# Moving the weight splits and half the token blend of a three-stage kernel into its last expert step, with one gather slot, an earlier projection and a reordered first mix half

## The chip, the cores and the metric

One core of one Trainium2 chip runs the whole program. The metric is the device time of one execution in microseconds (us), lower is better. The kernel before takes 581.48 us (median of 3 runs, 580.53 to 581.87).

## The reference, cut to what matters

```python
# 1: attention with a hash mask; q, k, v are (2, 8, 768, 64), proj is (64, 6)
q_bucket, k_bucket = hash of the signs of q @ proj, k @ proj
scores = where(q_bucket == k_bucket, q @ k.T / 8, -1e9)
x = softmax(scores) @ v                      # (2, 768, 512) over all heads
# 2: four experts, two of them chosen for each token
logits = x @ w_gate                          # gate from the two best, a softmax over them
for e in range(4):
    a = softmax(causal((x @ wq[e]) @ (x @ wk[e]).T / 8))
    out += gate[e] * (a @ (x @ wv[e]) @ wo[e])
# 3: channel mix; x_prev is x moved by one token
xk = mu_k * x + (1 - mu_k) * x_prev
xr = mu_r * x + (1 - mu_r) * x_prev
v  = relu(xk @ w_k) ** 2 @ w_v               # w_k is (512, 1024), w_v is (1024, 512)
out = sigmoid(xr @ w_r) * v                  # w_r is (512, 512)
```

## The kernel before, in words

TensorE (PE) multiplies in fp32 by three products of split operands: every matrix is kept as a rounded high part (made by ScalarE, ACT) and the low part that is left (made by VectorE, DVE), so each weight and each activation costs one ACT and one DVE operation before PE may read it. PSUM holds two pairs of banks `score[0]`, `score[1]` (each with a second bank that is free for most tiles), `turned[0..1]`, `side` and `mixed`.

**Experts.** Steps g = -1 to 4 (`LAST` = 4). Steps 0 to 3 each score one pair of experts of one sequence, in 12 slots: slots 0 to 5 are the six query tiles of the first expert, 6 to 11 those of the second. A tile with number t in its head has (t+1)*128 key columns. In a slot, each engine walks the same written-out order: projection of queries and keys (`project`, L1056, 12 matmuls of 384 columns for half of the tokens), the spread of the reciprocal sums (`spread_rinv`, L1077, slots 3 and 4; ACT copies it at L1223), the score tile (`score_tile`, L1086), the minimum on DVE (L1340), the exponential on ACT (L1241), the transposes of the tile two slots back (`turn`, L1106; first half copied by ACT at L1226, second half by DVE at L1343), the weighted sum of the values of the step before (`weigh`, L1118, called the gather below) and a spare product (`fill_spare`, L1146), which uses the score bank that a short tile leaves free. Spares are V (values and gate logits, 12 matmuls of 260 columns, copied by ACT at L1247) and O (output projection of 128 channels and half of the tokens, 6 matmuls of 384 columns, copied into `xT` by DVE at L1389). A new spare waits until the last one in the same bank has been copied. The last step has no scores: it turns the last two tiles, gathers, spreads, stores `y` (L1336 multiply on DVE, L1233 high part on ACT, L1348 low part on DVE) and makes the eight O products of the second sequence in slots 7 to 14. The queue of SyncE (SP) copies projected keys between partitions: `e_lo_done` releases two DMAs, and their landing two more (L987 to L992); a head's first score waits for all four.

**Lots.** The weights of the mix come as 20 lots of 128x512 through a ring of four raw buffers (`RING`): lots 0 to 7 are w_k, 8 to 11 w_r, 12 to 19 w_v. A lot is loaded (SP, L999), its high part made by ACT (L1260) and its low part by DVE (L1366); the load of lot n is issued when the low part of lot n-4 is done. `LOT_AT` says in which step and slot lots 0 to 11 are split.

**Blend.** The mixed tokens of the first half of the first sequence (`m_h00`, `m_l00`) are made in four pieces c during the expert stage: ACT scales (L1268, `NOW_AT`), DVE adds the earlier token (L1374), and one slot later (`BLEND_AT`) ACT makes the high part (L1273) and DVE the low part (L1379). PE then needs two groups of k ahead of the next stage (`early_group`, L1169): the first in slot 5 of the last step, the second at its end.

**Mix.** Steps p = 0 to 3, each for half of a sequence: eight groups f of k (12 matmuls of 384 columns each; ACT relu L1594 and high part L1600, DVE square L1643 and low part L1649), three r tiles (12 matmuls of 512 columns; ACT exponential L1607, DVE add 1 L1656 and reciprocal L1658) and three v tiles (24 matmuls; DVE multiplies, L1663). The blend of the next step's tokens is made in the slots f of steps 1 and 2, but in step 0 those slots hold the step's own second blend and lots, and the eight blends for step 1 stand behind the r tiles on ACT and DVE (`r_extras`): three behind each v tile. PE waits in step 1 for the fourth of them before its first k group (L1528), and its r tile g waits for the exponential of r tile g-2 (L1552).

## Time and profile before

| what | value |
|---|---|
| median of 3 runs | 581.48 us |
| lowest, highest | 580.53, 581.87 us |
| the profiled execution, whole | 580.78 us |
| its span, first to last instruction | 579.0 us |
| granted TensorE clock, mean share of full | 0.991 |
| attention | start to about 244 us |
| experts | about 244 to 407 us |
| channel mix | about 407 us to the end |

The profiled execution spends 1.8 us outside its span and lies 0.7 us below the median. A row of the timeline gives the start in us from the start of the span, the length in us, the engine (PE is the matrix array, PEld its weight load, SPq the queue of SyncE), the line of kernel.py, the operation, what it writes and reads, its shape and how many in a row; in square brackets the idle time of the engine before it and what ended that. Matmuls overlap: a matmul of 384 columns is shown with 0.34 us, and the next one starts 0.17 us after it.

### The profile page before, as it was taken

To read this page: it belongs to the slowest core of one execution; us is meant where nothing else is said; L and a number is where in the kernel's file an instruction comes from. 1 tells how busy PE (TensorE), PEld (TensorE's weight loads), DVE (VectorE), ACT (ScalarE), POOL (GpSimd) and SP (SyncE) were. 2 spreads that over 40 slices of the span, in tenths; PEclk is the share of its full clock that TensorE was granted. 3 is DMA by queue.
4 is the path that set the end of the run, shared out by engine and by line. 5 is a ranking of instruction groups with operands and counts; after the bars stand their busy time and mean duration, and the time that the engine had idled before them with its cause. 6 is when DMAs were issued, how large, how long until landed. Compare 5 with 4: busy or idle time off the path is not lost. (4 is left out here: it accounts for less than half of the span.)

```text
span 579.0 us, 9796 instructions
## 1 busy us (share of the span) xinstructions
PE 546.3 (94%) x3328; PEld 435.5 (75%) x3328; DVE 381.1 (66%) x790; ACT 342.2 (59%) x733; POOL 30.7 (5%) x48
## 2 busy tenths in 40 slices
PE   6899999999999999979999999769998989999997
PEld 5667777777767777579778878538986968988986
DVE  2887777777777777604654355647787894793482
ACT  2798787888888777615685645644653760650420
POOL 2000000000000000100131001010100000000000
PEclk9999999999999999999999999989999989999999
DMA  6654545353635360222232522103120001001001
GB/s 178 170 146 120 139 112 138 104 155 86 161 80 161 80 179 1 75 54 55 54 64 48 128 55 56 54 20 108 38 74 37 19 1 37 18 2 37 18 1 54
DMA packets 25619, 45.18 MB, mean 78 GB/s; under 512 B 4080, under 2 KB 11760, under 8 KB 25456
## 3 DMA queue, kind: packets, MB, share of 16 engines
q1 hardware_dynamic: 25184, 43.94, 28.7%
q10 hardware_dynamic: 400, 0.79, 0.6%
q8 instruction: 21, 0.34, 0.3%
q14 instruction: 14, 0.11, 0.1%
HBM read 17.97 MB, written 4.72 MB: 39 GB/s over the span
## 5 line engine op out<-in xcount | busy, mean ns | idle before, releaser
L699 DVE TENSOR_REDUCE smin<-score 128x1 f32<-128x768 f32 x96 | 91.9, 957 | 40.9 <-PE score L521 36.3
L614 ACT ACTIVATE prob<-score,sbias,ssc 128x768 f32<-128x768 f32 x96 | 95.4, 993 | 11.2 <-DVE sbias L702 8.5
L628 ACT COPY probT<-turned 128x384 f32<-128x384 f32 x144 | 63.8, 478 | 35.7 <-PE turned L533 35.6
L533 PE MATMUL turned<-ident,prob 128*128 128x128 f32 x576 | 78.7, 272 | 0.7 <-ACT probT L628 0.6
L520 PE MATMUL score<-arena 128*128 128x384 f32 x192 | 74.1, 386 | 4.8 <-ACT prob L614 3.1
L533 PEld LDWEIGHTS turned<-ident,prob 128*128 128x128 f32 x576 | 68.4, 140 | 5.4 <-issue 1.7
L553 PE MATMUL mixed<-probT,v_nat 128*64 128x384 f32 x360 | 68.0, 499 | 0.0
L521 PE MATMUL score<-arena 128*128 128x384 f32 x192 | 64.8, 337 | 0.0
L520 PEld LDWEIGHTS score<-arena 128*128 128x128 f32 x192 | 36.0, 188 | 31.7 <-issue 26.8
L1241 ACT ACTIVATE e_prob<-score,e_smin 128x128 f32<-128x128 f32 (+5 forms) x48 | 30.5, 636 | 23.3 <-DVE e_smin L1340 21.2
L1340 DVE TENSOR_REDUCE e_smin<-score 128x1 f32<-128x128 f32 (+5 forms) x48 | 29.6, 619 | 21.2 <-PE score L1103 21.2
L1594 ACT ACTIVATE relu<-score 128x384 f32<-128x384 f32 x32 | 15.6, 487 | 42.1 <-PE score L1521 38.8
L1658 DVE RECIPROCAL res<-res 128x512 f32<-128x512 f32 x12 | 40.2, 3353 | 0.4
L553 PEld LDWEIGHTS mixed<-probT,v_nat 128*64 128x64 f32 x360 | 21.8, 136 | 23.7 <-issue 23.7
L521 PEld LDWEIGHTS score<-arena 128*128 128x128 f32 x192 | 36.3, 189 | 0.0
L1115 PE MATMUL turned<-ident,e_prob 128*128 128x128 f32 x168 | 28.5, 283 | 6.2 <-ACT e_pT L1226 3.3
L1521 PE MATMUL score<-m_h,arena 128*128 128x384 f32 x128 | 32.6, 335 | 1.8 <-DVE m_l L1635 1.8
L1521 PE MATMUL score<-early,arena 128*128 128x384 f32 x168 | 29.5, 335 | 0.8 <-PEq L766 0.8
L1521 PEld LDWEIGHTS score<-early,arena 128*128 128x128 f32 x168 | 29.1, 188 | 1.2 <-issue 1.1
L1226 ACT COPY e_pT<-turned 128x384 f32<-128x384 f32 (+2 forms) x48 | 20.5, 426 | 15.2 <-PE turned L1115 15.0
L1100 PE MATMUL score<-early 128*128 128x512 f32 (+2 forms) x64 | 23.5, 368 | 5.7 <-DMA early<-early 3.2
L719 DVE COPY probT<-turned 128x384 f32<-128x384 f32 x48 | 26.5, 551 | 0.6 <-PE turned L533 0.6
(164 smaller groups left out, 1068.6 us busy)
## 6 DMA issues: line engine op xcount, KB each, us to landing
arena<-arena SPq DMA_DIRECT2D x45, 192.0 KB, 3.3
arena<-early SPq DMA_DIRECT2D x32, 192.0 KB, 3.5
early<-early SPq DMA_DIRECT2D x32, 192.0 KB, 3.0
qk<-in_qT_dram SPq DMA_DIRECT2D x16, 192.0 KB, 3.3
v_nat<-in_v_dram SPq DMA_DIRECT2D x8, 384.0 KB, 3.3
out_dram<-res SPq DMA_DIRECT2D x12, 256.0 KB, 2.0
qk<-in_kT_dram SPq DMA_DIRECT2D x15, 192.0 KB, 3.7
mlp_raw<-in_w_k_dram SPq DMA_DIRECT2D x8, 256.0 KB, 3.1
```

Of the source, the lines that this page charges most:

```text
L520: pe.matmul(o, qhl[h][:, w], khh[h][:, cols(n)], start=True, stop=False)
L521: ins = pe.matmul(o, qm[h][:, w], klm[h][:, cols(n)], start=False, stop=True)
L533: ins = pe.transpose(turned[half][:, j * P:(j + 1) * P], prob[s % 2][:, half, j * P:(j + 1) * P], ident[:, :])
L553: ins = pe.matmul(mix_bank(p, half)[hh * D:(hh + 1) * D, 0:HALF], v_nat[pp][:, hh, j, :], probT[pp][hh][:, j, cols(half)], start=(j == 0), ...
L614: act.activation(prob[s % 2][:, :, :], score[s % 2][:, :, 0:HALF], ACT.Exp, bias=sbias[:, s % 2, :], scale=ssc[:, s % 2, :], accum_out=ssu ...
L628: act.copy(*turned_copy(p, s, half)).then_inc(probT_act, 1)
L699: dve.tensor_reduce(smin[:, b, :], score[b][:, :, 0:HALF], AX.XY, ALU.min).then_inc(min_ready, 1)
L1115: ins = pe.transpose(turned[a][:, j * P:(j + 1) * P], e_prob[u % 2][:, kt * P:(kt + 1) * P], ident[:, :])
L1241: act.activation(e_prob[s % 2][:, 0:n], flat(s % 2)[:, 0:n], ACT.Exp, bias=e_smin[:, s % 2, :], scale=-1.0, accum_out=e_ssum[g % 2][:, h, ...
L1340: dve.tensor_reduce(e_smin[:, s % 2, :], flat(s % 2)[:, 0:n], AX.X, ALU.min).then_inc(e_min, 1)
L1521: ins = pe.matmul(o, a, b, start=(first and n == 3 * len(pairs) - 1), stop=(last and n == 0))
L1658: dve.reciprocal(res[:, t, :], res[:, t, :]).then_inc(sig_done, 1)
```

## The change

1. `PROJECT` goes, `TOGETHER = [(0, 0)]` comes: in step 0 both halves of the second head's projection stand in slot 0, ahead of the score tile, where the second half stood in slot 1. Elsewhere nothing moves.
2. Step -1 makes four V products (slots 6 to 9) in place of three, step 0 two (slots 1 and 2) in place of three.
3. The gather for the second half of queries stands whole in slot 8 (half in 8, half in 10 before), and in the last step whole in slot 2 (2 and 3 before).
4. No lot is split in step 3 any more (four were). In the last step they stand in slots 3, 4, 7 (two), 8, 9 (two) and 10 to 14.
5. Blend pieces 2 and 3 move from slots 8 and 9 of step 3 to slots 0 and 1 of the last step, with their second parts one slot later.
6. Of the eight O products of the last step ACT copies those with odd m, in its order ahead of the lots; DVE copies the others behind the lots.
7. In step 0 of the mix, ACT and DVE go r0, four lots, r1, v0, four blends, v1, four blends, r2, v2; the blends are interleaved: the next piece's first part stands ahead of a piece's second part. Other mix steps keep r, r, r, v, v, v. PE's own order in the mix is the same.

```diff
@@ experts: what stands in which slot
-            PROJECT = [(0, range(DC)), (1, range(DC))]
-            WEIGH = {2: [(0, j) for j in range(HT)], 8: [(1, j) for j in range(HT)], 10: [(1, j) for j in range(HT, NT)]}
+            TOGETHER = [(0, 0)]
+            WEIGH = {2: [(0, j) for j in range(HT)], 8: [(1, j) for j in range(NT)]}
-            WEIGH_LAST = {0: [(0, j) for j in range(HT)], 2: [(1, j) for j in range(HT)], 3: [(1, j) for j in range(HT, NT)]}
+            WEIGH_LAST = {0: [(0, j) for j in range(HT)], 2: [(1, j) for j in range(NT)]}
...
-                if ph > 1 or t >= len(PROJECT) or not e_scores_in(g + ph):
-                    return None
-                n, chunks = PROJECT[t]
-                return ph, 1 - ph, n, chunks, chunks[-1] == DC - 1
+                if ph > 1 or t > 1 or not e_scores_in(g + ph) or (t == 1 and (g, s - 1) in TOGETHER):
+                    return []
+                return [(ph, 1 - ph, n) for n in ((0, 1) if (g, s) in TOGETHER else (t,))]
...
-            LOT_AT = {(LAST - 1, 3): 0, (LAST - 1, 4): 1, (LAST - 1, 5): 2, (LAST - 1, 11): 3,
-                      **{(LAST, 7 + n): 4 + n for n in range(LOT_V - 4)}}
-            NOW_AT = {(LAST - 1, NT + c): c for c in range(DC)}
+            LOT_AT = {(LAST, 3): [0], (LAST, 4): [1], (LAST, 7): [2, 3], (LAST, 8): [4], (LAST, 9): [5, 6],
+                      **{(LAST, 10 + n): [7 + n] for n in range(LOT_V - 7)}}
+            NOW_AT = {(LAST - 1, NT): 0, (LAST - 1, NT + 1): 1, (LAST, 0): 2, (LAST, 1): 3}
...
-                    return dict(zip(slots(g), V[:HT]))
+                    return dict(zip(slots(g), V[:4]))
                 if g == 0:
-                    return dict(zip(range(1, 1 + HT), V[HT:]))
+                    return dict(zip(range(1, 3), V[4:]))
...
+            def kept_by_act(g, c):
+                return g == LAST and c[2] % 2 == 1
@@ ACT, experts
+                        if c and c[0] == "O" and kept_by_act(g, c):
+                            a, m = c[1:]
+                            act.wait_ge(spare_filled, c_spare(g, c))
+                            act.copy(xT[:, (g // 2 - 1) * DC + m, 1 + a * HALF:1 + (a + 1) * HALF],
+                                     score[s % 2][:, 1, 0:HALF]).then_inc(out_kept_act, 1)
@@ DVE, experts
-                        if c and c[0] == "O":
+                        if c and c[0] == "O" and not kept_by_act(g, c):
@@ mix, ACT and DVE behind the eight groups of k
+            def behind(p):
+                if p > 0:
+                    return [("r", t) for t in range(OT)] + [("v", t) for t in range(OT)]
+                ahead = [m for m in mix_list(0) if m[0] == 1]
+                return [("r", 0), ("lots", list(range(LOT_PACE[FC], LOTS))), ("r", 1), ("v", 0), ("mixes", ahead[:DC]),
+                        ("v", 1), ("mixes", ahead[DC:]), ("r", 2), ("v", 2)]
...
+                        elif kind == "mixes":
+                            add_before(p, what[0], i)
+                            for m, following in zip(what, what[1:] + [None]):
+                                if following:
+                                    add_before(p, following, i)
+                                mix_rest(p, m, i)
```

PE from step -1 to slot 1 of step 0; `score<-wvg` is a V product's matmul (the last three rows of one stand first), `side` and `mixed` the two halves of a projection, `score<-early` a score tile. Before:

```order
L1036 MATMUL side<-arena 128x384 x12
L1100 MATMUL score<-early 128x256
L1101 MATMUL score<-early 128x256
L1103 MATMUL score<-later,identb 128x128
L1036 MATMUL mixed<-arena 128x384 x12
L1100 MATMUL score<-early 128x256
L1101 MATMUL score<-early 128x256
L1103 MATMUL score<-later,identb 128x128
```

The same place in the change (its line numbers are 4 or 5 higher), from the last rows of the fourth V product on:

```order
L1041 MATMUL score<-wvg_h,arena 128x260 x2
L1041 MATMUL score<-wvg_l,arena 128x260
L1041 MATMUL side<-arena 128x384 x12
L1041 MATMUL mixed<-arena 128x384 x12
L1104 MATMUL score<-early 128x256
L1105 MATMUL score<-early 128x256
L1107 MATMUL score<-later,identb 128x128
L1104 MATMUL score<-early 128x256
```

The second half of the projection and one more V product now stand ahead of the first score tile.

DVE at the head of the last expert step's O products; `arena<-mlp_raw` is the low part of a lot, `xT<-score` an O copy. Before:

```order
L1336 TENSOR_TENSOR y_f<-mixed,e_rinv_b 128x384
L1348 TENSOR_TENSOR y_l<-y_f,y_h 128x384
L1336 TENSOR_TENSOR y_f<-score,e_rinv_b 128x384
L1348 TENSOR_TENSOR y_l<-y_f,y_h 128x384
L1366 TENSOR_TENSOR arena<-mlp_raw,arena 128x4x128
L1389 COPY xT<-score 128x384
L1366 TENSOR_TENSOR arena<-mlp_raw,arena 128x4x128
L1389 COPY xT<-score 128x384
```

In the change:

```order
L1366 TENSOR_TENSOR arena<-mlp_raw,arena 128x4x128 x2
L1340 TENSOR_TENSOR y_f<-mixed,e_rinv_b 128x384
L1352 TENSOR_TENSOR y_l<-y_f,y_h 128x384
L1340 TENSOR_TENSOR y_f<-score,e_rinv_b 128x384
L1352 TENSOR_TENSOR y_l<-y_f,y_h 128x384
L1366 TENSOR_TENSOR arena<-mlp_raw,arena 128x4x128 x2
L1391 COPY xT<-score 128x384
L1366 TENSOR_TENSOR arena<-mlp_raw,arena 128x4x128 x3
L1391 COPY xT<-score 128x384
```

Two lots now stand ahead of the first `y`, two ahead of the first O copy and three ahead of the second.

DVE in step 0 of the mix, behind the lots; `both` is a blend's add, `m_l` its low part, `res<-res` with RECIPROCAL an r tile, `res<-side,res` and `res<-mixed,res` the v tiles. Before:

```order
L1656 TENSOR_SCALAR res<-res 128x512
L1658 RECIPROCAL res<-res 128x512
L1656 TENSOR_SCALAR res<-res 128x512
L1658 RECIPROCAL res<-res 128x512
L1663 TENSOR_TENSOR res<-side,res 128x512
L1628 SCALAR_TENSOR_TENSOR both<-xT,one_mu,now 128x384
L1635 TENSOR_TENSOR m_l<-both,m_h 128x384
L1628 SCALAR_TENSOR_TENSOR both<-xT,one_mu,now 128x384
```

In the change:

```order
L1663 TENSOR_SCALAR res<-res 128x512
L1665 RECIPROCAL res<-res 128x512
L1669 TENSOR_TENSOR res<-side,res 128x512
L1636 SCALAR_TENSOR_TENSOR both<-xT,one_mu,now 128x384 x2
L1643 TENSOR_TENSOR m_l<-both,m_h 128x384
L1636 SCALAR_TENSOR_TENSOR both<-xT,one_mu,now 128x384
L1643 TENSOR_TENSOR m_l<-both,m_h 128x384
L1636 SCALAR_TENSOR_TENSOR both<-xT,one_mu,now 128x384
```

The third r tile has moved from ahead of the eight blends to behind them, and two adds stand ahead of the first low part.

## Rows read from the trace of the kernel before

**Rows 1.** Timeline of PE, end of step -1 and start of step 0.

```profile
252.16 2.25 PE L1036 MATMUL side<-arena 128*128 128x384 f32 x12
257.63 0.38 PE L1100 MATMUL score<-early 128*128 128x256 f32 x1 [3.23 <-DMA early<-early]
...
258.01 3.90 PE L1036 MATMUL mixed<-arena 128*128 128x384 f32 x12
...
262.02 0.48 PE L1036 MATMUL score<-wvg_h,arena 128*128 128x260 f32 x2
...
263.55 0.34 PE L1100 MATMUL score<-early 128*128 128x384 f32 x1
```

**Rows 2.** Timeline of SyncE's queue, the first head's copies.

```profile
250.57 0.47 SPq L988 DMA_DIRECT2D early<-early  x1
...
254.60 0.60 SPq L992 DMA_DIRECT2D early<-early  x1
```

**Rows 3.** Stretches: from:to, length, busy us (count) by engine, granted clock, DMA.

```profile
258.13:261.54 3.41, 3.41 (x12) 3.41 (x12) 0.29 (x1) 0.46 (x2) 0.00 (x0) 0.50 0.00 0
...
384.42:387.83 3.41, 3.41 (x18) 2.12 (x14) 1.52 (x5) 1.31 (x4) 1.50 (x2) 0.50 0.27 81
...
473.17:476.58 3.41, 3.41 (x9) 2.67 (x9) 3.38 (x3) 0.00 (x0) 0.00 (x0) 0.50 0.00 0
```

**Rows 4.** Groups of PE, 345 to 408 us: busy, mean ns, idle before, releasers.

```profile
L1036 PE MATMUL score<-y_h,wo_h 128*128 128x384 f32 x28 | 10.3, 366 | 0.4 <-DVE xT L1389 0.3
L1115 PE MATMUL turned<-ident,e_prob 128*128 128x128 f32 x57 | 10.2, 295 | 5.8 <-ACT e_pT L1226 3.1 <-DVE e_pT L1343 2.7
...
L1100 PE MATMUL score<-early 128*128 128x256 f32 (+2 forms) x18 | 6.7, 372 | 1.7 <-ACT e_prob L1241 1.1 <-DVE xT L1389 0.7
...
L1140 PE MATMUL score<-e_pT,vg 128*64 128x384 f32 (+2 forms) x24 | 3.7, 440 | 0.7 <-DVE e_pT L1343 0.7
```

**Rows 5.** Groups of ACT and DVE, 345 to 408 us, same view.

```profile
L1241 ACT ACTIVATE e_prob<-score,e_smin 128x768 f32<-128x768 f32 (+5 forms) x13 | 8.5, 654 | 9.0 <-DVE e_smin L1340 7.7 <-PE turned L1115 1.2
...
L1389 DVE COPY xT<-score 128x384 f32<-128x384 f32 x14 | 7.7, 552 | 2.4 <-PE score L1036 2.4
...
L1260 ACT CAST arena<-mlp_raw 128x512 fp32r<-128x512 f32 x12 | 7.1, 615 | 3.7 <-DMA mlp_raw<-in_w_r_dram 3.7
...
L1366 DVE TENSOR_TENSOR arena<-mlp_raw,arena 128x512 fp32r<-128x512 f32 x8 | 5.5, 688 | 4.5 <-ACT arena L1260 4.5
```

**Rows 6.** Timeline of PE, LAST: tile 10, first spread, first early group.

```profile
382.04 0.52 PE L1115 MATMUL turned<-ident,e_prob 128*128 128x128 f32 x3 [2.21 <-ACT e_pT L1226]
...
390.84 0.55 PE L1082 MATMUL side<-ident,e_rinv_w 128*128 128x128 f32 x3
...
393.07 2.33 PE L1036 MATMUL score<-early,arena 128*128 128x384 f32 x12
```

**Rows 7.** Loads of the lots (L999), from issue to landing.

```profile
DMA to landing us min/median/max: 2.6/2.7/3.2
```

**Rows 8.** Timeline of PE in the mix, its three waits.

```profile
440.10 0.50 PE L1521 MATMUL side<-wv_h,sq_h 128*128 128x512 f32 x1 [0.30 <-DVE res L1663]
447.60 0.62 PE L1521 MATMUL score<-m_h,arena 128*128 128x384 f32 x2 [1.77 <-DVE m_l L1635]
...
472.41 0.50 PE L1521 MATMUL turned<-arena,m_h 128*128 128x512 f32 x1 [2.42 <-ACT res L1607]
```

**Rows 9.** Timeline of DVE in the mix, steps 0 and 1.

```profile
432.48 3.35 DVE L1658 RECIPROCAL res<-res 128x512 f32<-128x512 f32 x1
...
441.73 0.62 DVE L1628 SCALAR_TENSOR_TENSOR both<-xT,one_mu,now 128x384 f32<-128x384 f32 x1
...
443.52 0.62 DVE L1628 SCALAR_TENSOR_TENSOR both<-xT,one_mu,now 128x384 f32<-128x384 f32 x1
...
455.08 0.55 DVE L1643 TENSOR_TENSOR sq<-relu 128x384 f32<-128x384 f32 x1
...
457.24 0.55 DVE L1643 TENSOR_TENSOR sq<-relu 128x384 f32<-128x384 f32 x1
```

More of the change, by code:

```diff
@@ L891, in sides_of @@
                 for s in slots(g):
-                    pr = projects(g, s)
-                    if pr and pr[4]:
-                        got.append(("T", pr[1], pr[2]))
+                    got += [("T", h, n) for _, h, n in projects(g, s)]
                     if s in r_at(g):
@@ L1054, in wait_mixed, with project @@
                         pe.wait_ge(y_stored, c_half(*stored[-1]))
-                def project(g, s):
-                    ahead, h, n, chunks, last = projects(g, s)
+                def project(g, s, ahead, h, n):
                     pair = g + ahead
@@ L1066, in project @@
                         wait_mixed(g, s)
-                    for c in chunks:
+                    for c in range(DC):
                         if ahead and pair == 2 and n == 0 and c < DC - 1:
@@ L1321, in _ @@
                     for s in slots(g):
-                        pr = projects(g, s)
-                        if pr and pr[4]:
-                            h, n = pr[1:3]
+                        for _, h, n in projects(g, s):
                             dve.wait_ge(e_hi, c_prep(g, (h, n)))
@@ L1453, in extras @@
                 return [("mix", mix_list(p)[f])] if p < G - 1 else []
-            def r_extras(p, t):
-                if p == 0:
-                    got = [("lot", n) for n in range(LOT_PACE[FC + t], LOT_PACE[FC + t + 1])] if t < OT else []
-                    ahead = [m for m in mix_list(0) if m[0] == 1]
-                    return got + [("mix", m) for m in ahead[3 * (t - OT):3 * (t - OT + 1)] if t >= OT]
-                return []
+            def behind(p):
[4 more added lines that the diff above has]
+                        ("v", 1), ("mixes", ahead[DC:]), ("r", 2), ("v", 2)]
             def per_half(pick, by=1):
@@ L1602, in step @@
                             split_lot(what) if kind == "lot" else mix(p, what, i)
-                    for t in range(2 * OT):
-                        if t < OT:
-                            act.wait_ge(r_filled, d_t(p, t, i))
-                            act.wait_ge(res_free[t], i * 32 + 16 * (1 + p))
-                            act.activation(res[:, t, :], r_bank[(p * OT + t) % 2][:, 0:DM], ACT.Exp, scale=-1.0).then_inc(sig_exp, 1)
-                        for kind, what in r_extras(p, t):
-                            if kind == "mix":
-                                take_now(p, what, i)
-                            split_lot(what) if kind == "lot" else mix(p, what, i)
+                    for kind, what in behind(p):
+                        if kind == "r":
+                            act.wait_ge(r_filled, d_t(p, what, i))
+                            act.wait_ge(res_free[what], i * 32 + 16 * (1 + p))
+                            act.activation(res[:, what, :], r_bank[(p * OT + what) % 2][:, 0:DM], ACT.Exp,
+                                           scale=-1.0).then_inc(sig_exp, 1)
+                        elif kind == "lots":
+                            for n in what:
+                                split_lot(n)
+                        elif kind == "mixes":
+                            take_now(p, what[0], i)
+                            for m, following in zip(what, what[1:] + [None]):
+                                if following:
+                                    take_now(p, following, i)
+                                mix(p, m, i)
                 run_halves(act, step)
@@ L1651, in step @@
                             split_lot(what) if kind == "lot" else mix_rest(p, what, i)
[L1652 to L1670 removed]
+                    for kind, what in behind(p):
+                        if kind == "r":
+                            dve.wait_ge(sig_exp, d_t(p, what, i))
+                            dve.tensor_scalar(res[:, what, :], res[:, what, :], 1.0, None, ALU.add).then_inc(sig_den, 1)
+                            dve.wait_ge(sig_den, d_t(p, what, i))
+                            dve.reciprocal(res[:, what, :], res[:, what, :]).then_inc(sig_done, 1)
+                        elif kind == "v":
+                            dve.wait_ge(v_filled, d_t(p, what, i))
+                            dve.wait_ge(sig_done, d_t(p, what, i))
+                            dve.tensor_tensor(res[:, what, :], v_bank[(p * OT + what) % 2][:, 0:DM], res[:, what, :],
+                                              ALU.mult).then_inc(res_done, 1)
+                        elif kind == "lots":
+                            for n in what:
+                                split_lot(n)
+                        elif kind == "mixes":
+                            add_before(p, what[0], i)
+                            for m, following in zip(what, what[1:] + [None]):
+                                if following:
+                                    add_before(p, following, i)
+                                mix_rest(p, m, i)
```

60 lines of the change are left out of this document (20 added, 40 removed).

## The prediction, made before the change was run

> **What bounds the kernel now.** I read the page first (PE is busy nearly throughout), so time can be won only where PE waits, where its clock is low, or by less PE work; then the stretches with granted clock, the PE groups by window, and the timelines of PE and of the engine that ends each of its waits. The reader is to see four things.
>
> Start of step 0 of the experts: PE ends a projection half at 254.4, and the first score stands still until 257.63 for the landing of the copies between partitions [rows 1]. The queue issued the first copy at 250.57 and the last at 254.60 [rows 2], when PE had only just stopped: a latency that only other PE work can cover. Behind it the clock is at half, 1.2 of 2.4 GHz [rows 3], and the next 12 matmuls take 3.90 where the same 12 took 2.25 just before [rows 1].
>
> From 345 to 408 (steps 3 and LAST) PE idles 5.8 + 1.7 + 0.7 + 0.4 = 8.6 us, nearly all before transposes and scores, for ACT's and DVE's exponentials and copies [rows 4]. ACT and DVE are not full there; they wait for each other [rows 5], and lots and blends lengthen that chain. A second stretch of half clock lies here [rows 3].
>
> In the mix PE waits three times: 0.30 for the product of the first v tile, 1.77 for the fourth blend, 2.42 for the exponential of step 1's first r tile, and behind the last a third stretch of half clock [rows 8, 3]. Elsewhere in the mix it waits for nothing, so what is won is kept to the end.
>
> A wait costs more than its idle time: at full overlap a matmul of 384 columns follows after 0.17 though it is shown with 0.34, so each restart loses some 0.17. And a low-clock stretch of 3.41 holds 1.7 of full-speed work, so costs up to 1.7 (1.65 at the first, 3.90 - 2.25).
>
> **Head of step 0 (parts 1, 2 of the change).** Ahead of the first score now stand one V product, 263.55 - 262.02 = 1.53 [rows 1], and the second half of the projection, about 2.15 net of overlap. 254.3 + 1.5 + 2.1 = 257.9, against 257.63 for the landing: the wait is covered almost exactly. Nothing that issues the copies moves: their low parts were done by 250.57. Won: 3.23 of wait with its restart, 3.4, and 1.65 of clock, 5.0. Given back: the first minimum on DVE now stands behind the second half's low part, so the exponentials of tiles 0 and 1 come close to when PE wants their banks; following ACT and DVE slot by slot I find 0.1 to 0.6 of new waits in slots 2 to 5. The second head's copies are issued 4 us sooner, and its first score is 4.4 sooner, so that stays covered. Taken: **-4.5**. Ends: -3.3 (only the wait goes) and -5.1.
>
> **One gather in slot 8 (part 3).** Same matmuls in one run: one restart fewer in steps 1 to 3 and LAST, at most 0.17 each. Slots 9 to 11 keep only scores and transposes, about 3.4 of PE work, against ACT's exponentials and copies; step 0 has no gather at all there and PE loses only some 0.5 in its slots 9 to 11. In step 2 the gate arithmetic stands on DVE in slot 10, worth 0.3. For steps 1 and 2: **0**, ends -0.4 and +0.9.
>
> **Step 3 and LAST (parts 3 to 6).** Step 3 loses four lots (ACT 4 x 0.615, DVE 4 x 0.688 [rows 5]) and two of its four blends. I redid both engines' order by hand with the durations of rows 5, starting from 357. Waits that stay in step 3: three of about 0.25 in slots 6 and 7, where blends 0 and 1 are, 1.2 in slot 11 for the exponential of slot 9 (its gather is no longer between), 0.3 for the turn of tile 10. The second low clock stretch goes, since what made it, 2.21 of idle [rows 6] and another wait soon after, both for copies behind the last blends, is gone. In LAST 0.85 before the gather, where blend 2 holds up the last copy on DVE. So the first spread, at 390.84 now [rows 6], starts about 383.8 with the whole gather already done; 1.44 of that gather stood behind it, so 8.5 is won up to here.
>
> Then it is given back, because the lots have gone into a chain. First: from the spread to the first O product is 4.4 now, the second part of the gather included (early group 393.07 to 395.2 [rows 6]). In the change the second spread waits about 0.65 for the copy of the first, with no gather between; the early group waits until lot 0 is split, 0.615 + 0.688 behind that copy [rows 5]; the first y waits on DVE for lots 0 and 1, and its three operations take about as long as an O copy, 0.552, each. Sum 5.1 with 1.44 less work: 2.15 lost. Second: the O products. The first DVE copy stands behind lots 2 and 3, done about 3.4 after the first O began; the third product wants that bank at 2.1: 1.3 lost. The next DVE copy stands behind lot 6, whose load is issued after lot 2's low part and lands 2.6 to 3.2 later [rows 7]: high, low and copy (0.615 + 0.688 + 0.552) end at 7.0, and the fifth product wants it at 5.6: 1.3 lost. The later copies are in time, half of them on ACT. Now the O phase loses 0.4 [rows 4] and its restarts, so 2.0 net. 8.5 - 2.15 - 2.0 = **-4.4**. Ends: -1.5 (each remaining wait half as long again, 1.2 to 1.5 each in step 3) and -8.5 (neither loss comes).
>
> **Mix (part 7).** DVE: the second reciprocal ends at 435.83 (432.48 + 3.35), then v0 at once instead of behind a third reciprocal, so v2's wait of 0.30 goes, with restart 0.46. The four blends: serially one takes 1.79 (441.73 to 443.52) [rows 9], interleaved about 1.2, DVE's own two operations; all four are ready at 441.2 instead of 447.5, well before PE ends v2 at 445.1: the 1.77 goes, 1.93 with restart. After them DVE still has v1, four blends, r2 with its 3.35 and v2: it ends about 450.8 instead of 455.08 [rows 9]. It then goes 2.16 per group (455.08 to 457.24) where PE needs 2.09, and reaches the first r tile of step 1 4.3 sooner, while PE reaches its third 2.4 sooner: of the 2.42 some 0.5 to 1.3 stays, 1.6 is won. What is late next is the same exponential. The low clock behind it goes, as the 1.77 wait today leaves the clock alone: 1.8 (with the partly overlapped neighbours). Sum **-5.8**. Ends: -3.5 (the clock still falls) and -6.8 (all goes).
>
> **The rule on the clock.** The clock fell three times, each time behind over 2 us of idle (3.23, 2.21 and 2.42), and not behind 1.77 [rows 1, 3, 6, 8]. By these rows none of the waits left (1.3 at most) lowers it, and the sum is -14.7. But the fall at 384.42 came with a second wait close behind the 2.21, and LAST will have six waits in 20 us: if close waits add up, it falls there again, and the sum is -13.0 with one fall, -11.3 with two. That is the first rival. The Trainium skill (TensorE: Matmul & The Clock Gate, Part 1) says that throttled is the default state and that activity releases it; that speaks for adding up.
>
> **Sum.** -4.5 + 0 - 4.4 - 5.8 = -14.7 against the profiled execution's 580.78: 566.1. The median lies 0.7 above that execution, so I say **566.5**. A measurement of this kernel can tell about 0.2%, 1.2 us, from no change.
>
> **The rivals.**
> 1. The clock falls once or twice more, in LAST among the close waits or at step 1's r tile. For it: the pair of waits before 384.42. Against: each is shorter. 1.7 each: 568 to 570. Chance 0.15.
> 2. The O copies queue worse: DVE in LAST has 12 lots, 4 copies and y in order, and one late load moves all behind it. Of the 8.5 only 3 remain, or the waits in slots 9 to 11 of step 3 double: 569 to 572. Chance 0.11.
> 3. They queue less: exponentials and copies overlap better than my hand order allows, and half of the 6 us given back comes home: 562 to 564. Chance 0.10.
> 4. The other side: the ring doesn't run ahead. If each of lots 4 to 11 waited for its own load, issued only after the one before is split, with the O copies in the same order, a lot would take 2.7 + 0.615 + 0.688 = 4.0 [rows 5, 7], eight 32, where the products and the last early group take 13.3 in my count. That is +19: 585. It decides from 15 us of waits in the O phase on. Against: four loads are ahead in the ring, and a load is issued at the split of the lot four back. Chance 0.03.
> 5. The change doesn't do what it says at the head: the copies land later than 257.6 because the projection's high part on ACT or another transfer is in their way, and the wait only moves. 569 to 571. Chance 0.03.
>
> **How the numbers follow.** The forecast (564 to 568) has 0.58. Below 562 I see 0.02, above 572 without rival 4 0.01; the small rest is spread between. Range 562.0 to 571.0: it takes in the bounds of the terms in common combinations (all good ends -20.8, all bad ones -7.4, neither likely together) and leaves out the tails of rivals 2 and 4. Faster by over 0.2%: 0.95, within 0.2%: 0.02, slower: 0.03 (rival 4).
>
> **What would show it.** Right: no PE wait for a DMA near 257, the first stretch of half clock gone; PE groups of steps 3 and LAST with about 6 us idle, the longest before O products for DVE's `xT`, and before the early group; no wait before step 1's first k group; one of 0.5 to 1.3 before its third r tile. Wrong: a stretch of half clock between 370 and 405 (rival 1), idle before the O products over 4 us (rival 2), ACT idle for `mlp_raw` over 8 us (rival 4), a wait for a DMA still near 257 (rival 5).

## The result, and the profile after

The change takes **564.81 us** (median of 4 runs, 564.71 to 565.45) against 581.62 (4 runs of the kernel before beside it, 580.53 to 581.87): a ratio of 0.9717, with a 95% interval of 0.97 to 0.9734. The forecast was 566.5 with a range of 562 to 571. The profiled execution of the change took 565.45 us, its span is 563.7.

To see where the time went, I measure each point of the program from the start of the first V product of step -1. Everything ahead of it is unchanged, but it takes 245.4 to 246.4 us in different executions. In those where the clock first comes to full at 4.4 to 5.8 us (four of them lose it again for 3.41 us at 7.8 to 8.1) it ends by 245.8, in those where that comes at 10.3 or later it ends at 246.1 or later. A difference of medians therefore carries some tenths that have nothing to do with an edit. The points leave that out, but are not free of it everywhere: up to the spread in LAST the same work agrees within 0.1 from run to run, while the O products behind it take 11.26 to 11.82 us in the seven runs that have them as in the change, so a point behind them is good to about 0.3 either way. By the points the change is 16.01 us shorter, and 0.70 of it is lost again in the profiled execution by a late start: 580.78 - 16.01 + 0.70 = 565.47.

| stretch | forecast | measured |
|---|---|---|
| head of step 0 | -4.5 | -5.05 |
| steps 1 and 2, to step 3 slot 1 | 0 | +0.55 |
| step 3 and LAST | -4.4 | -5.39 |
| mix | -5.8 | -6.11 |
| sum | -14.7 | -16.01 |

Head of step 0, timeline of PE in the change; it answers to [rows 1]:

```profile
254.17 0.29 PE L1041 MATMUL score<-wvg_l,arena 128*128 128x260 f32 x1
254.30 2.24 PE L1041 MATMUL side<-arena 128*128 128x384 f32 x12
256.38 2.24 PE L1041 MATMUL mixed<-arena 128*128 128x384 f32 x12
258.46 0.28 PE L1104 MATMUL score<-early 128*128 128x256 f32 x1
```

The fourth V product, both halves of the projection and the first score follow each other with no bracket at the end of a row, so nothing is waited for. The clock by stretches of the same head and of the places where it fell before, columns as in [rows 3]:

```profile
257.00:264.00 7.00, 7.00 (x53) 6.38 (x51) 2.85 (x6) 3.46 (x12) 0.00 (x0) 1.00 0.39 81
385.00:396.00 11.00, 8.44 (x47) 7.81 (x46) 8.04 (x14) 6.59 (x14) 0.00 (x0) 1.00 0.56 168
446.00:459.00 13.00, 12.48 (x64) 11.15 (x63) 12.84 (x25) 11.56 (x25) 0.00 (x0) 1.00 0.00 0
```

The clock is full in all three (1.00, its level of 2.4 GHz), also where PE is busy for only 8.44 of 11 us. Groups of PE in the change from 342 to 396 us, against [rows 4]:

```profile
L1041 PE MATMUL score<-y_h,wo_h 128*128 128x384 f32 x28 | 10.2, 366 | 3.0 <-DVE xT L1391 2.6 <-DVE y_l L1352 0.5
...
L1119 PE MATMUL turned<-ident,e_prob 128*128 128x128 f32 x53 | 8.5, 277 | 1.0 <-ACT e_pT L1228 0.6 <-DVE e_pT L1347 0.4
...
L1104 PE MATMUL score<-early 128*128 128x256 f32 (+2 forms) x16 | 5.9, 369 | 0.7 <-ACT e_prob L1243 0.7
...
L1144 PE MATMUL score<-e_pT,vg 128*64 128x384 f32 (+2 forms) x24 | 3.5, 436 | 0.8 <-DVE e_pT L1347 0.8
L1041 PE MATMUL score<-early,arena 128*128 128x384 f32 x16 | 3.2, 342 | 0.7 <-DVE arena L1366 0.7
...
L1086 PE MATMUL side<-ident,e_rinv_w 128*128 128x128 f32 x12 | 2.1, 282 | 0.6 <-ACT e_rinv_b L1225 0.6
```

The 5.8 us before transposes have become 1.0, and 3.0 stand before the O products, where 0.4 stood. Summed over these rows PE idles 6.8 us; the prediction said about 6. The timeline of PE in LAST, against [rows 6]:

```profile
375.29 3.45 PE L1144 MATMUL score<-e_pT,vg 128*64 128x384 f32 x24 [0.79 <-DVE e_pT L1347]
378.67 0.55 PE L1086 MATMUL side<-ident,e_rinv_w 128*128 128x128 f32 x3
379.79 0.55 PE L1086 MATMUL side<-ident,e_rinv_w 128*128 128x128 f32 x3 [0.57 <-ACT e_rinv_b L1225]
381.03 2.35 PE L1041 MATMUL score<-early,arena 128*128 128x384 f32 x12 [0.70 <-DVE arena L1366]
383.84 0.41 PE L1041 MATMUL score<-y_h,wo_h 128*128 128x384 f32 x1 [0.46 <-DVE y_l L1352]
...
387.31 0.44 PE L1041 MATMUL score<-y_h,wo_h 128*128 128x384 f32 x1 [1.13 <-DVE xT L1391]
...
391.09 0.45 PE L1041 MATMUL score<-y_h,wo_h 128*128 128x384 f32 x1 [1.43 <-DVE xT L1391]
...
395.37 0.87 PE L1041 MATMUL score<-early,arena 128*128 128x384 f32 x4
```

From spread to first O product: 383.84 - 378.67 = 5.17; the O products: 395.37 - 383.84 = 11.53, where the kernel before takes 9.47. The mix has one PE wait left, before the third r tile of step 1, the third of [rows 8]; PE's timeline:

```profile
458.70 0.50 PE L1523 MATMUL turned<-arena,m_h 128*128 128x512 f32 x1 [0.52 <-ACT res L1609]
```

And the timeline of DVE, against [rows 9]:

```profile
426.53 0.63 DVE L1669 TENSOR_TENSOR res<-side,res 128x512 f32<-128x512 f32 x1
427.08 1.14 DVE L1636 SCALAR_TENSOR_TENSOR both<-xT,one_mu,now 128x384 f32<-128x384 f32 x2
428.27 0.56 DVE L1643 TENSOR_TENSOR m_l<-both,m_h 128x384 fp32r<-128x384 f32 x1
...
430.52 1.22 DVE L1643 TENSOR_TENSOR m_l<-both,m_h 128x384 fp32r<-128x384 f32 x2
...
436.86 0.43 DVE L1663 TENSOR_SCALAR res<-res 128x512 f32<-128x512 f32 x1
...
441.38 0.55 DVE L1651 TENSOR_TENSOR sq<-relu 128x384 f32<-128x384 f32 x1
```

The first four blends are done at 430.52 + 1.22 = 431.74, 4.1 us before PE's first k group of step 1 at 435.87, and the eight take 436.86 - 427.08 less the v tile of 0.6, some 1.15 each.

### The profile page after: what moved, and what is told of

Same layout as the page of the kernel before. It is cut to its first block and busy times, and to the rows that moved or that the text cites. A ratio compares the mean times of both kernels' runs of the same rounds, so it can differ in the third digit from the quotient of the medians.

```text
span 563.7 us, 9796 instructions
## 1 busy us (share of the span) xinstructions
PE 540.3 (96%) x3328; PEld 433.1 (77%) x3328; DVE 379.7 (67%) x786; ACT 343.2 (61%) x737; POOL 31.0 (5%) x48
## 5 line engine op out<-in xcount | busy, mean ns | idle before, releaser
L1119 PE MATMUL turned<-ident,e_prob 128*128 128x128 f32 x168 | 27.2, 277 | 1.2 <-ACT e_pT L1228 0.7
```

The costliest lines, as they stand in the source:

```text
L1119: ins = pe.transpose(turned[a][:, j * P:(j + 1) * P], e_prob[u % 2][:, kt * P:(kt + 1) * P], ident[:, :])
```

## The experiments

Each edit is made to the changed kernel. Points are measured as above, against the change. "Before" ran beside each group of four: 581.75, 580.94 and 581.12 us (7, 9 and 9 runs).

| edit | median, us (range) | ratio to before, 95% | points, end |
|---|---|---|---|
| head undone | 570.63 (570.47 to 570.94) | 0.982 (0.9785 to 0.9854) | +5.10 |
| mix undone | 571.59 (569.23 to 571.76) | 0.9822 (0.9781 to 0.9862) | +6.40 |
| mix, blends one after the other | 569.62 (569.31 to 569.95) | 0.9809 (0.9787 to 0.9831) | +4.63 |
| mix, old order, interleaved | 565.04 (564.58 to 565.82) | 0.9731 (0.9708 to 0.9754) | -0.17 |
| lots back in step 3 | 567.74 (567.65 to 568.49) | 0.9768 (0.9734 to 0.9802) | +3.71 |
| blends back in step 3 | 571.18 (570.85 to 572.47) | 0.9837 (0.9817 to 0.9857) | +6.39 |
| DVE makes all O copies | 565.26 (564.26 to 565.66) | 0.9732 (0.9714 to 0.9751) | -0.25 |
| gathers split again | 564.63 (564.22 to 565.0) | 0.9714 (0.9679 to 0.9749) | -0.70 |
| lots spread | 562.91 (562.52 to 563.42) | 0.9691 (0.9672 to 0.9709) | -1.96 |
| lots spread, last gather split | 562.86 (562.27 to 563.17) | 0.9689 (0.9671 to 0.9708) | -2.49 |
| four lots early | 562.41 (561.66 to 563.0) | 0.9683 (0.9659 to 0.9706) | -3.06 |
| four lots early, gathers split | 561.53 (561.11 to 562.42) | 0.9672 (0.9649 to 0.9695) | -3.71 |

### Head of step 0: parts 1 and 2 undone

```diff
-            TOGETHER = [(0, 0)]
+            TOGETHER = []
-                    return dict(zip(slots(g), V[:4]))
+                    return dict(zip(slots(g), V[:HT]))
-                    return dict(zip(range(1, 3), V[4:]))
+                    return dict(zip(range(1, 1 + HT), V[HT:]))
```

> Parts 1 and 2 undone, all else as in the change. My theory (the wait of 3.2 us for the copies between partitions comes back, and the clock falls behind it): 3.4 + 1.65 = 5.0 us slower than the change, 569.9 us, with a PE wait near 258 us. Rival (the fall of the clock was an accident of that run and doesn't come with the wait): 3.4 us slower, 568.2 us. Rival (ACT and DVE limit step 0 anyway): under 2 us slower, below 567.

Measured 570.63. PE's timeline at the first score:

```profile
258.28 0.38 PE L1104 MATMUL score<-early 128*128 128x256 f32 x1 [3.21 <-DMA early<-early]
```

And the stretch of half clock behind it, by the view of stretches:

```profile
259.69:263.10 3.41, 3.41 (x14) 3.32 (x13) 0.56 (x2) 0.48 (x1) 0.00 (x0) 0.50 0.02 5
```

The wait and the half clock are both back, for 5.0 expected. From the middle of step 0 on the points stand at 4.8 to 5.1, and at the end at 5.10: what is won here is kept to the end.

### Mix: all of part 7 undone

The old order, blends one after the other.

```diff
-                return [("r", 0), ("lots", list(range(LOT_PACE[FC], LOTS))), ("r", 1), ("v", 0), ("mixes", ahead[:DC]),
-                        ("v", 1), ("mixes", ahead[DC:]), ("r", 2), ("v", 2)]
+                return [("r", 0), ("lots", list(range(LOT_PACE[FC], LOTS))), ("r", 1), ("r", 2),
+                        ("v", 0), *[("mixes", [m]) for m in ahead[:3]], ("v", 1), *[("mixes", [m]) for m in ahead[3:6]],
+                        ("v", 2), *[("mixes", [m]) for m in ahead[6:]]]
```

> Part 7 undone: r0, lots, r1, r2, then v tiles with the blends behind them, not interleaved, as before. My theory: waits of 0.46, 1.93 and about 2.6 us (with restarts) are back, and the clock falls behind the last: 6.1 us slower than the change, 570.9 us. Rival (the clock fell only because the old stretch had lost time before it): 4.4 us slower, 569.2 us, granted clock full in the mix. Rival (the order matters only for the fourth blend): 2.4 us slower, 567.2 us.

Measured 571.59, and +6.40 by the points: 0.46 at the second v product, 2.05 more at the first k group, 3.5 more across the third r tile; the first 0.27 stands ahead of the mix already, where the edit changes nothing. PE's three waits stand as in [rows 8]:

```profile
430.97 0.50 PE L1524 MATMUL side<-wv_h,sq_h 128*128 128x512 f32 x1 [0.34 <-DVE res L1670]
...
438.46 0.44 PE L1524 MATMUL score<-m_h,arena 128*128 128x384 f32 x1 [1.72 <-DVE m_l L1644]
...
463.30 0.50 PE L1524 MATMUL turned<-arena,m_h 128*128 128x512 f32 x1 [2.43 <-ACT res L1610]
```

Part 7 does two things, an order and an interleaving. The next two runs take them apart.

### Mix: new order, blends one after the other

```diff
-                return [("r", 0), ("lots", list(range(LOT_PACE[FC], LOTS))), ("r", 1), ("v", 0), ("mixes", ahead[:DC]),
-                        ("v", 1), ("mixes", ahead[DC:]), ("r", 2), ("v", 2)]
+                return [("r", 0), ("lots", list(range(LOT_PACE[FC], LOTS))), ("r", 1), ("v", 0), *[("mixes", [m]) for m in ahead[:DC]],
+                        ("v", 1), *[("mixes", [m]) for m in ahead[DC:]], ("r", 2), ("v", 2)]
```

> Mix step 0 keeps the new order (third r tile behind the blends), but each blend is finished before the next begins. Theory (the interleaving carries the win: it takes some 0.6 us off DVE for each of eight blends, and the order alone only decides where PE waits): the first four blends are still done before PE ends v2, so nothing waits there, but DVE comes out of the blends 4.8 us later, as before the change, and PE reaches step 1's third r tile 2.5 us sooner than before: the wait there grows from 2.4 to about 5 us, the clock falls behind it, and the time is that of the mix undone, 571 to 572 us. Rival (the order carries it): only the r tile's wait of before comes back, with the clock, 3.5 more than the change: 567.5 to 568.5.

Measured 569.62: between the two forecasts, so neither held in its number. DVE's timeline shows the mechanism:

```profile
426.13 0.61 DVE L1636 SCALAR_TENSOR_TENSOR both<-xT,one_mu,now 128x384 f32<-128x384 f32 x1
427.32 0.56 DVE L1643 TENSOR_TENSOR m_l<-both,m_h 128x384 fp32r<-128x384 f32 x1 [0.58 <-ACT m_h L1583]
427.91 0.62 DVE L1636 SCALAR_TENSOR_TENSOR both<-xT,one_mu,now 128x384 f32<-128x384 f32 x1
429.11 0.56 DVE L1643 TENSOR_TENSOR m_l<-both,m_h 128x384 fp32r<-128x384 f32 x1 [0.58 <-ACT m_h L1583]
...
440.81 0.43 DVE L1663 TENSOR_SCALAR res<-res 128x512 f32<-128x512 f32 x1
```

Every blend now holds DVE still for 0.58 while ACT makes the high part: eight in 440.81 - 426.13 less 0.6, 1.76 each and not 1.15. From V's start DVE comes to step 1's first square 4.66 us later than in the change (445.34 - 245.65 against 441.38 - 246.35). What I had wrong is where that is paid, and so how much. PE is held up inside the k groups first, when both of its banks wait for ACT's relu, and what is left is waited for at the r tile:

```profile
447.40 0.44 PE L1523 MATMUL score<-m_h,arena 128*128 128x384 f32 x1 [1.94 <-ACT relu L1596]
...
462.64 0.50 PE L1523 MATMUL turned<-arena,m_h 128*128 128x512 f32 x1 [1.65 <-ACT res L1609]
```

A wait of 5 at one place can't build up, since two banks let PE run ahead by two groups only. In the mix the clock fell once, from 448.26 to 451.67, behind the 1.94. In sum PE loses 4.63, just what DVE comes later by: a low clock costs less than its 1.7 where PE would have had to wait for DVE anyway.

### Mix: old order, blends interleaved

```diff
-                return [("r", 0), ("lots", list(range(LOT_PACE[FC], LOTS))), ("r", 1), ("v", 0), ("mixes", ahead[:DC]),
-                        ("v", 1), ("mixes", ahead[DC:]), ("r", 2), ("v", 2)]
+                return [("r", 0), ("lots", list(range(LOT_PACE[FC], LOTS))), ("r", 1), ("r", 2), ("v", 0), ("mixes", ahead[:DC]),
+                        ("v", 1), ("mixes", ahead[DC:]), ("v", 2)]
```

> The other half of part 7: blends interleaved, but all three r tiles ahead of the v tiles as before. Theory (interleaving carries it): the 0.30 wait for v2's product comes back with its restart, 0.46; the fourth blend is ready 2.4 us sooner than before and so is no longer waited for, at most 0.3; DVE leaves the blends as early as in the change, so the r tile's wait stays near 0.5 and the clock does not fall: 565.2 to 565.9 us. Rival (the order carries it): the k group's wait of 1.8 and with it 2 us come back: 567 or more.

Measured 565.04, 0.04% from the change: not to be told from it, and the theory's k group without a wait and full clock are there. The second v product waits again,

```profile
430.58 0.50 PE L1523 MATMUL side<-wv_h,sq_h 128*128 128x512 f32 x1 [0.34 <-DVE res L1669]
```

which costs 0.42 to 0.55 by the points, and the wait of 0.52 before the third r tile, which I expected to stay, is gone, as PE comes there that much later: -0.17 in sum. The four cases of the mix, in us against the change, are: old order one after the other +6.40, new order one after the other +4.63, old order interleaved -0.17, both 0. **The interleaving is worth 4.6 to 6.6, the order 1.8 without it and nothing with it.** These are single traces, and the expert stage ahead of the mix, the same in all four, ends at +0.27, -0.26 and -0.05 in the first three; read from the start of the mix the interleaving is worth 4.9 to 6.3 and the order 1.2. Little of what the order is worth is DVE's time: from V's start DVE reaches the first square of step 1 at 199.80 in the old order and at 199.68 in the new. The clock makes the difference. In the old order it falls behind the last wait, from 464.25 to 467.67, and the points grow from 4.79 to 6.38 in that stretch; in the new one it falls ahead of the third r tile, and the wait there, 1.65 against 2.43, is shorter by about as much as PE lost before it.

### Step 3: the lots back, the blends back

```diff
@@ lots back in step 3
-            LOT_AT = {(LAST, 3): [0], (LAST, 4): [1], (LAST, 7): [2, 3], (LAST, 8): [4], (LAST, 9): [5, 6],
-                      **{(LAST, 10 + n): [7 + n] for n in range(LOT_V - 7)}}
+            LOT_AT = {(LAST - 1, 3): [0], (LAST - 1, 4): [1], (LAST - 1, 5): [2], (LAST - 1, 11): [3],
+                      **{(LAST, 7 + n): [4 + n] for n in range(LOT_V - 4)}}
@@ blends back in step 3
-            NOW_AT = {(LAST - 1, NT): 0, (LAST - 1, NT + 1): 1, (LAST, 0): 2, (LAST, 1): 3}
+            NOW_AT = {(LAST - 1, NT + c): c for c in range(DC)}
```

> Part 4 undone alone: lots 0 to 3 in slots 3, 4, 5 and 11 of step 3 and one lot per slot from slot 7 of the last step; blends, ACT's copies and the rest as in the change. My theory (lots in step 3 cost 3 to 4 us of waits there, and lots in the last step give back about 4 us: early group and y 1.5, O products 2.5): within 1 us of the change, 563.8 to 565.8 us. Rival (lots in step 3 were the loss and the last step takes them nearly free): 3 us or more slower, above 567.8 us.

> Undoes part 5 alone: the four blend pieces stand in slots 6 to 9 of step 3 again. Theory (what step 3 wins comes from the blends as well as the lots: putting the lots back cost 6.7 us up to the first spread, of which some 1.7 was the clock and 5 the chain): pieces 2 and 3 put two ACT and two DVE operations of about 0.6 each back into slots 8 to 10, so step 3 ends 2.5 to 4 us later, and LAST gives little back: 567.3 to 568.8 us. Rival (the lots were the whole load, blends fit in the idle time of ACT and DVE): under 1 us more than the change, 564.8 to 565.8.

Lots back: 567.74, so my theory of "no difference" fell. The rival has the time within 0.1 us (above 567.8) but not the reason, as the last step does not take the lots nearly free. At the first spread the points stand at +6.69, at the first O product at +5.10, at the end at +3.71: four lots in step 3 cost 6.7 there, and LAST without them gives back 3.0. Blends back: 571.18, above my 568.8. Its chain, PE's timeline:

```profile
369.63 0.50 PE L1104 MATMUL score<-early 128*128 128x512 f32 x1 [1.16 <-ACT e_prob L1243]
...
371.00 0.63 PE L1119 MATMUL turned<-ident,e_prob 128*128 128x128 f32 x4 [0.35 <-ACT e_pT L1228]
373.85 0.88 PE L1119 MATMUL turned<-ident,e_prob 128*128 128x128 f32 x3 [2.22 <-ACT e_pT L1228]
375.50 0.69 PE L1119 MATMUL turned<-ident,e_prob 128*128 128x128 f32 x2 [0.78 <-DVE e_pT L1347]
376.12 2.83 PE L1144 MATMUL mixed<-e_pT,vg 128*64 128x384 f32 x12
```

The waits, with 0.74 before the last gather 3.5 us more than in the change, are what the theory said (2.5 to 4). What it did not have is the clock, low for twice as long as in any other such stretch, 373.33 to 380.16:

```profile
373.33:376.74 3.41, 2.12 (x7) 1.09 (x9) 2.96 (x7) 2.25 (x5) 0.00 (x0) 0.50 0.01 2
376.74:380.16 3.42, 3.42 (x18) 2.07 (x14) 0.52 (x2) 0.35 (x1) 1.62 (x2) 0.50 0.00 0
```

The 12 gather matmuls in it take 2.83 where they take 1.52 at full clock. The two costs don't add. Either one alone costs 6.4 to 6.7 up to the spread, 13.0 in sum. Both together, in the kernel before, cost 9.8 there: 12.87 - 4.51 = 8.36 by the points, and 1.44 of gather that stood behind the spread. (That kernel also has the gathers split, worth some 0.5.) Most of the 3.2 between is the clock: apart the two have three low stretches of 3.41 us, together one. An estimate from the rows takes half of the time in which PE is busy in them: 1.7 with the lots, 2.8 with the blends (half of 2.12 + 3.42), 1.7 in the kernel before (half of the 3.41 at 384.42 in [rows 3]). Without the clock the parts then cost 5.0 and 3.6 apart and 8.1 together, which nearly adds. With either part back a wait of over 1 us returns in step 3 (1.27 with the lots, 1.16 and 2.22 with the blends), where the change has 0.79 at most.

The lots' run also speaks on the clock. It fell at 379.90 though no wait of the 15 us before that is over 1.00. Its low stretch, and the waits in PE's timeline:

```profile
379.90:383.31 3.41, 3.41 (x14) 1.62 (x12) 1.23 (x3) 0.51 (x1) 0.00 (x0) 0.50 0.01 3
```

```profile
372.70 0.50 PE L1104 MATMUL score<-early 128*128 128x512 f32 x1 [0.88 <-ACT e_prob L1243]
374.72 0.74 PE L1119 MATMUL turned<-ident,e_prob 128*128 128x128 f32 x5 [0.55 <-ACT e_pT L1228]
378.06 0.55 PE L1119 MATMUL turned<-ident,e_prob 128*128 128x128 f32 x3 [0.63 <-DVE e_pT L1347]
379.61 5.14 PE L1144 MATMUL score<-e_pT,vg 128*64 128x384 f32 x24 [1.00 <-DVE e_pT L1347]
```

### LAST: who copies the O products

```diff
-                return g == LAST and c[2] % 2 == 1
+                return False
```

> Undoes part 6 alone: DVE copies all eight O products again, behind the lots of the change. Theory (DVE is the late engine in the O products; two of PE's waits there are for its copies already): four copies of 0.55 more on DVE, 2.2 us, of which part fits where DVE is idle for ACT's high parts: 0.6 to 1.5 more, 565.4 to 566.3. Rival (DVE has room, the waits come from ACT's high parts of the lots alone, and ACT loses four copies): within 0.3 of the change or below it.

Measured 565.26, ending at -0.25 by the points: the theory fell, and part 6 is worth nothing that can be measured (its O products take 11.44, inside the 11.26 to 11.82 of the others). PE waits 1.15 and 1.22 where it waited 1.13 and 1.43, for the same two copies: those of even m, which stand behind pairs of lots either way.

### LAST: where the gather and the lots stand

```diff
@@ gathers split again
-            WEIGH = {2: [(0, j) for j in range(HT)], 8: [(1, j) for j in range(NT)]}
+            WEIGH = {2: [(0, j) for j in range(HT)], 8: [(1, j) for j in range(HT)], 10: [(1, j) for j in range(HT, NT)]}
-            WEIGH_LAST = {0: [(0, j) for j in range(HT)], 2: [(1, j) for j in range(NT)]}
+            WEIGH_LAST = {0: [(0, j) for j in range(HT)], 2: [(1, j) for j in range(HT)], 3: [(1, j) for j in range(HT, NT)]}
@@ lots spread
+            LOT_AT = {(LAST, 2): [0, 1], (LAST, 5): [2, 3], **{(LAST, 7 + n): [4 + n] for n in range(LOT_V - 4)}}
@@ four lots early
+            LOT_AT = {(LAST, 2): [0, 1, 2, 3], **{(LAST, 7 + n): [4 + n] for n in range(LOT_V - 4)}}
```

> Part 3 undone: the gather of the second half of queries in slots 8 and 10 of steps 1 to 3 and in slots 2 and 3 of the last step. My theory (one gather slot is worth nothing by itself, and costs where it leaves slots 9 to 11 or the spread uncovered): PE waits in slots 9 to 11 and for the first spread's copy shrink, 0.5 to 1.5 us faster than the change, 563.3 to 564.3 us. Rival (one slot saves restarts): 0.3 to 0.7 us slower, 565.1 to 565.5 us.

> Same lots, other slots of the last step: lots 0 and 1 in slot 2, 2 and 3 in slot 5, one each in slots 7 to 14 (in the change: slots 3, 4, two in 7, 8, two in 9, one each in 10 to 14). Theory (in the O products PE waits for DVE's copies because pairs of lots stand ahead of them; lots taken before the spread find ACT and DVE with free time): the waits of 1.13 and 1.43 for xT and the 0.70 for lot 0 go, with their restarts, 3 to 3.7 us: 560.8 to 562.3. Rival (the load on ACT and DVE in the last step is what it is, and waits only move): within 0.7 us of the change, 564.1 to 565.5.

> As the spread lots, and the gather of the last step split again over slots 2 and 3 (half of it between the first spread and the second). Theory: half a gather, about 1.4 us of PE, covers the 0.57 of wait between the spreads and part of what the first y needs, so 0.5 to 0.8 less than the spread lots alone: about 560.5 us. Rival (it only moves the wait behind the early group, as it did with the lots unchanged, where the split of both gathers won 0.2 to 0.7): within 0.2 of the spread lots alone.

> Lots 0 to 3 all in slot 2 of the last step, where ACT stood idle for 2.2 us and DVE for 1.8 ahead of the spread in the run with spread lots; lots 4 to 11 one each in slots 7 to 14. Theory (lots 2 and 3 in slot 5 held up the second y, and that the first copy): the wait of 1.34 for xT goes and the 0.77 behind it shrinks, because the loads of later lots are issued sooner: 560.6 to 561.6 us. Rival (the O products are bound by the number of operations on DVE, wherever the lots stand): within 0.5 of the spread lots, 562.4 to 563.4.

> As four lots early, with both gathers split as before the change (parts 3 undone: slots 8 and 10, and 2 and 3 in the last step). Theory (each split covers a wait behind ACT or DVE: 0.18 and 0.5 us): 0.5 to 0.7 less than four lots early, 560.0 to 561.0 us, the fastest so far. Rival (with the lots early the split covers nothing, as its medians with the spread lots were equal): within 0.2 of four lots early.

The split gathers win back 0.57 at the start of step 3. In LAST the waits of 0.57 and 0.70 go and one of 1.24 for `y_l` takes their place: -0.70 in all by the points, 0.68 of it ahead of the O products, and 564.63 by the median, too little for the medians to show and less than the 563.3 to 564.3 expected. Part 3 is thus a small loss.

The spread lots end at -1.96, between theory (3 to 3.7) and rival (0.7 at most). The wait for lot 0 went, but two lots in slot 5 held up the second y on DVE, and so the first copy, and PE waited 1.34 and 0.77 for `xT`. The gather split on top is 0.53 by the points, as its theory said (0.5 to 0.8), and 0.05 by the medians, as its rival said. The two profiled executions differ in how their attention stage fell (245.77 and 246.23), which hides the gain there; for the medians that is not shown. With lots 2 and 3 moved ahead of the spread, DVE's timeline has `y` free of them:

```profile
377.46 1.29 DVE L1365 TENSOR_TENSOR arena<-mlp_raw,arena 128x512 fp32r<-128x512 f32 x2
...
381.94 0.56 DVE L1339 TENSOR_TENSOR y_f<-score,e_rinv_b 128x384 f32<-128x384 f32 x1
383.08 0.56 DVE L1351 TENSOR_TENSOR y_l<-y_f,y_h 128x384 fp32r<-128x384 f32 x1 [0.58 <-ACT y_h L1234]
383.60 0.69 DVE L1365 TENSOR_TENSOR arena<-mlp_raw,arena 128x512 fp32r<-128x512 f32 x1
384.21 0.55 DVE L1390 COPY xT<-score 128x384 f32<-128x384 f32 x1
```

PE then waits 0.29, 0.21 and 0.32 for the copies. That is -3.06 by the points; the median, 562.41, is above the 561.6 expected. With both gathers split as well it is -3.71 and 561.53 us (560.0 to 561.0 expected), 0.9672 of before and 3.3 us (0.6%) below the change: **the fastest version here**. Its split covers what the four lots alone left, 0.57 between the spreads. The operations on DVE are the same in number in all of these runs, so it is not their number that bound the O products, but what stood ahead of `y` and of the even copies.

## Why the prediction was right, and where it was off

The time and the sign came out as forecast, each stretch lies within its stated ends, and the sum of the points is 1.3 us more than the 14.7 said. Of the steps, point by point:

- **Head, -4.5; measured -5.05.** Wait and clock both went, as in the sum's -3.4 and -1.65. The term given back came too: the score of slot 5 waits 0.24 for an exponential, the first row below, and the points fall there from 5.10 to 4.54, the upper end of the 0.1 to 0.6 said. What the sum did not have is that some 0.5 comes home again behind it, most of it where the kernel before waits for DVE among the transposes, the second row; so -5.05, and the near agreement with -5.0 of wait and clock is in part luck. The run with the head undone puts it at 5.10.

```profile
264.91 0.50 PE L1104 MATMUL score<-early 128*128 128x512 f32 x1 [0.24 <-ACT e_prob L1243]
276.12 0.55 PE L1115 MATMUL turned<-ident,e_prob 128*128 128x128 f32 x3 [0.16 <-DVE e_pT L1343]
```

- **One gather slot, 0; measured +0.55 in steps 1 to 3.** Right in size within its ends, and of the sign of the upper one. The largest piece is a wait of 0.42 for DVE at the start of step 3. Undoing it returns 0.57 there.
- **Step 3, 8.5 up to the first spread; measured 9.8.** Mis-sized: of the waits I had left there, 3.1 in sum, PE shows 0.30, 0.44, 0.55 and 0.79, so 2.1. The wait in slot 11 is 0.44, not 1.2.
- **Spread to first O product, 5.1; measured 5.17**, with the three waits at the three places named. **O products, 2.0 lost; measured 2.06**, with 1.13 and 1.43 at the third and fifth product, where 1.3 and 1.3 was said. The run with four lots early shows that the cause was the right one too: its O products take 10.05, so three quarters of the loss go when the lots move.
- **Mix, -5.8; measured -6.11.** The wait left is 0.52, at the low end of 0.5 to 1.3. The first square of step 1 comes at 450.6 in the time of before (441.38 + 9.2 by the points), against 450.8 forecast. But what I put down to the order (v0 ahead of the third reciprocal, 0.46) is given back by that reciprocal standing later; the runs put all of the gain on the interleaving.
- **The rule on the clock failed as a rule.** I read that it falls behind over 2 us of idle and not behind 1.77, and that no wait up to 1.3 lowers it. For the change this came out: full clock to 563.56, so none of the three losses of before is left, and rival 1 did not come. But with the lots back it fell behind waits of 0.88, 0.55, 0.63 and 1.00, and with serial blends behind 1.94. That close waits add up, as rival 1 had it, fits the lots' run; no run here isolates it. The Trainium skill (TensorE: Matmul & The Clock Gate, Part 1) says that activity is what releases the throttle. The lots' run fits that: its longest wait there is 1.00, and the low clock comes. What keeps the clock at full from 385 to 396 in the change, with waits of 1.13 and 1.43, I can't say from these runs.
- **Rivals.** 2 (copies queue worse), 4 (the ring does not run ahead) and 5 (the head not realised) have no trace here: ACT idles 1.8 us in all for `mlp_raw`. A part of rival 3 is true: exponentials and copies in step 3 overlapped better than my hand order let them.

The medians differ by 16.8 us and the points by 16.0. The rest is within what the attention stage varies by. One of the three timed executions with the mix undone was 2.4 us faster than the others, and one of before was at 578.32 against 581.75. One stretch of half clock less does not explain them by what is on record: their mean granted clock, 0.994 and 0.985, is no higher than that of the others (0.997, and 0.985 to 0.991). The cause stays open.

## What to carry to other kernels

Where two engines make the halves of a result in turn (ACT high, DVE low), start the next piece before the second half of this one: that took 0.6 us off each of eight blends, and it was worth more than any reordering of whole tiles. Work that only has to be done by some time later (lots) belongs where its engines stand idle ahead of a chain, not in pairs in front of the copies that PE waits for. And two loads on one chain need not add up: apart the lots and the blends cost 3.2 us more than together, of which the three stretches of half clock against one make an estimated 2.8. So undo each alone, and count the low stretches, before you credit either.

## What the runs showed of the hardware

The granted clock cannot be told from the longest wait. It fell in the profiled executions behind 3.21, 2.43 and 1.94 us of idle, in the blends' run within a wait of 2.22, 0.52 before its end, and in the lots' run behind four waits of 1.00 at most. In the change it stayed full through waits of 0.57, 0.70, 0.46, 1.13 and 1.43, and with serial blends in the new order through one of 1.65. Once it came back only after 6.83 us, where the last 0.52 of the 2.22 and a wait of 0.78 lie in the low stretch; in the other falls in the experts and the mix it was back after 3.41.
